# A two-layer dense mixture of experts in split fp16: the second product of seven experts by seven quarter products, its sums kept in DRAM

**Trace summary.** The page is one execution under the profiler, slowest core; times in us unless marked ns, Lnnn a source line. Parts: engine busy times, 40 slices in busy tenths (PEclk is TensorE's granted clock), DMA queues, the critical chain, the costliest instruction groups (busy, mean ns, idle before and its releaser), DMA issues.

```text
span 2022.7 us, 46297 instructions
## 1 busy us (share of the span) xinstructions
PE 1977.6 (98%) x19498; PEld 1436.0 (71%) x19498; DVE 1208.6 (60%) x1733; ACT 729.2 (36%) x1214; POOL 298.0 (15%) x261
## 2 busy tenths in 40 slices
PE   7999998999999999999999999999999999899998
PEld 6888865667777777767677777677777776577675
DVE  6888866657566555655565565566555555644433
ACT  5666433323333333332333333333333333222221
POOL 0663435202001100200020020002000000221110
PEclk9999999999999999999999999999999999899999
DMA  7233221032333234234322433432245541731700
GB/s 211 62 71 71 96 97 59 24 121 77 112 127 139 80 118 159 90 112 137 122 97 84 165 108 121 139 121 97 82 167 175 219 166 69 301 129 37 285 19 8
DMA packets 122187, 236.39 MB, mean 117 GB/s; under 512 B 62326, under 2 KB 64758, under 8 KB 120704
## 3 DMA queue, kind: packets, MB, share of 16 engines
q1 hardware_dynamic: 107712, 161.46, 23.2%
q10 hardware_dynamic: 10272, 62.53, 9.1%
q0 software_dynamic: 4000, 9.45, 1.4%
HBM read 183.99 MB, written 53.08 MB: 117 GB/s over the span
## 4 chain that ended last, share of the span: by engine, by line
PE 89%; issue 3%; POOL 2%; DVE 2%; DMA 1%; SPq 1%; ACT 1%; POOLq 0%; DVEq 0%
PE ps L896 34%; PE ps L869 29%; PE ps L1062 6%; PE ps L1046 4%; PE ps L773 3%; PE ps L788 3%; PE ps L1048 2%; PE ps L832 2%; PE ps L752 2%; POOL arena L647 1%; POOL arena L641 1%; PE ps L761 1%; DMA arena<-in_moe_w_dram 1%; DMA arena<-in_k_dram 1%; PE ps L737 1%
## 5 line engine op out<-in xcount | busy, mean ns | idle before, releaser
L896 PE MATMUL ps<-arena 128*128 128x512 f16 x3456 | 794.2, 379 | 8.4 <-DVE arena L1573 8.4
L869 PEld LDWEIGHTS ps<-arena 128*128 128x128 f16 x10584 | 613.7, 98 | 62.7 <-issue 2.6
L869 PE MATMUL ps<-arena 128*128 128x128 f16 x10584 | 634.0, 219 | 2.7 <-issue 2.1
L896 PEld LDWEIGHTS ps<-arena 128*128 128x128 f16 x3456 | 328.5, 98 | 350.9 <-DVE arena L1573 8.9
L1199 ACT ACTIVATE arena<-arena 128x512 f16<-128x512 f32 x189 | 119.1, 630 | 505.1 <-DVE arena L1580 505.1
L1467 DVE SCALAR_TENSOR_TENSOR arena<-arena,wsc 128x1024 f16<-128x1024 f32 x145 | 191.6, 1344 | 65.5 <-ACT arena L1126 62.0
L1580 DVE SCALAR_TENSOR_TENSOR arena<-ps,arena 128x512 f32<-128x512 f32 x189 | 130.6, 691 | 142.0 <-PE ps L869 141.8
L581 POOL PARTITION_ALL_REDUCE wm<-wg x32 | 13.0, 408 | 1119.3 <-DVE wg L1444 954.6
L1586 DVE SCALAR_TENSOR_TENSOR arena<-arena 128x512 f16<-128x512 f32 x189 | 134.4, 724 | 51.3 <-ACT arena L1199 46.8
L1444 DVE TENSOR_REDUCE wg<-arena 128x1 f32<-128x1024 f32 x128 | 147.1, 1210 | 29.8 <-DMA arena<-in_moe_w_dram 25.1
L1191 ACT ACTIVATE arena<-ps 128x512 f32<-128x512 f32 x189 | 110.0, 591 | 139.6 <-PE ps L869 139.6
(11 more groups left out here) (219 smaller groups left out, 1899.7 us busy)
## 6 DMA issues: line engine op xcount, KB each, us to landing
arena<-in_moe_w_dram SPq DMA_DIRECT2D x32, 2048.0 KB, 9.2
arena<-x_sums ACTq DMA_DIRECT2D x63, 896.0 KB, 4.9
split_weights<-arena SPq DMA_DIRECT2D x64, 512.0 KB, 3.2
arena<-split_weights SPq DMA_DIRECT2D x8, 4096.0 KB
arena<-in_q_dram SPq DMA_DIRECT2D x16, 288.0 KB, 3.6
arena<-in_k_dram SPq DMA_DIRECT2D x16, 288.0 KB, 3.9
arena<-in_v_dram SPq DMA_DIRECT2D x2, 2304.0 KB, 12.8
x_sums<-arena ACTq DMA_DIRECT2D x3, 1536.0 KB, 5.3
```

Source lines behind the costliest of these rows:

```text
L869: last = pe.matmul(o[:, 128 * a:128 * a + 128], wq[slot][:, k, sw, c, 128 * a:128 * a + 128], xb[:, blk % 3, at:at + 128], start=(a == 0 a ...
L896: last = pe.matmul(ps[:, Y_PS + tt, :], hbuf[:, odd, sh, tt, f, :], w2[slot][:, sw, D * f:D * f + D], start=(f == 0 and (sh, sw) == (0, 0) ...
```

**Timings so far.**

| engine | busy us | share of the span |
|---|---|---|
| PE (TensorE) matmul | 1977.6 | 98% |
| PEld (weight load, overlaps PE) | 1436.0 | 71% |
| DVE | 1208.6 | 60% |
| ACT | 729.2 | 36% |
| POOL (GpSimd) | 298.0 | 15% |

**Task.**

```python
N, D, E, F = (2304, 512, 8, 1024)
def _moe_ref(x, w_gate, w1, w2):
    logits = x @ w_gate
    P = np.exp(logits - logits.max())
    for _ in range(8):
        P /= P.sum(1, keepdims=True) + 1e-09
        P /= P.sum(0, keepdims=True) + 1e-09
        P *= N / E
    out = np.zeros((N, D), dtype=np.float32)
    for e in range(E):
        h = np.maximum(x @ w1[e], 0.0)
        ye = h @ w2[e]
        out += P[:, e:e + 1] * ye
    return out
```

**Patch.** For experts 1 to 7 the second layer too is made of seven chained products of quarters, 12 matmuls of 256 columns each (84 in a block). Its token sums are made per block on GpSimd from the quarters of the hidden layer; ACT and DVE cut seven operands (A11, A12, A22, S1 to S4) into high and low halves, `hq`. The weights of the second layer are cut in 7 pieces, three of them after four sums on GpSimd. Each quarter product is added into `acc` by DVE (256 columns of one tile). The space for this comes from `acc`, which now has two blocks and passes through DRAM: each block is loaded before and stored after it is added to, for every expert. The order of the first layer's products, the steps of the weight jobs and of the loads change with it.

```diff
-        acc = view(O_ACC, NT * D, f32).rearrange("p (j d) -> p j d", j=NT)
+        acc = view(O_ACC, 2 * BT * D, f32).rearrange("p (u t d) -> p u t d", u=2, t=BT)
+        hq = view(O_H, 7 * 2 * 512, f16).rearrange("p (k s n) -> p k s n", k=7, s=2)
...
-            return [(n, k, 7, "A", e + 1, 0, 0), (n + 1, k + 7, 4, "A", e + 1, 1, 3),
-                    (n + 2, k + 11, 4, "B", e, 0, 5), (n + 3, k + 15, 4, "B", e, 1, 7)]
+            return [(n, k, 7, "A", e + 1, 0, 2), (n + 1, k + 7, 7, "A", e + 1, 1, 12),
+                    (n + 2, k + 14, 4, "B", e, 0, 22), (n + 3, k + 18, 4, "B", e, 1, 30)]
...
+        HI_AT = {7: {2: (0,), 3: (1, 2), 5: (3, 4), 6: (5,), 7: (6,)}, 4: {2: (0,), 3: (1,), 5: (2, 3)}}
+        LO_AT = {7: {3: (0, 1), 4: (2,), 5: (3,), 6: (4,), 7: (5, 6)}, 4: {3: (0, 1), 5: (2, 3)}}
+        TSUM_AT = {3: (0, 1), 4: (2, 3)}
...
-        ORDER = {0: (1, 5), 1: (2, 6), 2: (3, 7), 3: (4,)}
+        ORDER = {0: (1, 5), 1: (6, 2), 2: (7, 3), 3: (4,)}
+        ORDER2 = {0: (1, 2), 1: (6, 5), 2: (7, 3), 3: (4,)}
...
+            def token_sums(n, odd):
+
+                a11, a12, a22 = (sum_of(name, odd) for name in ("A11", "A12", "A22"))
+                s1, s3 = sum_of("S1", odd), sum_of("S3", odd)
+                pool.wait_ge(relu_done, 3 * n + 2)
+                pool.wait_ge(part_read, 4 * n + 4)
...
+                pool.tensor_tensor(s1, a22, s3, ALU.add)\
...
+                pool.tensor_tensor(s3, a11, s3, ALU.subtract)\
...
+                pool.tensor_tensor(a11, a11, s1, ALU.subtract)\
...
+                pool.tensor_tensor(a12, a12, a11, ALU.add)\
...
+                            if k == 0 and not (first and par == 0):
+                                token_sums(NB * e + blk - NB, (par + blk) % 2)
...
+                            if at == 1:
+                                across(wm[:, :], wg[:, :], RMAX, wmax_done, n + 1, wall_done)
+                            if pieces == 7 and at in TSUM_AT:
+                                weight_sums(we, m, k0, TSUM_AT[at])
...
+            def product2(e, blk, ub, q, slot):
...
+                if q in (5, 6, 7, 3, 4):
+                    pe.wait_ge(q_read, 7 * n + Q_TURN[{5: 2, 6: 1, 7: 6, 3: 5, 4: 7}[q]])
+                pe.wait_ge(part_lo, 7 * n + HQ_TURN[name])
+                o = Y2[q]
+                m = 0
+                for c in range(4):
+                    for sh, sw in ((0, 0), (0, 1), (1, 0)):
+                        last = pe.matmul(o, hq[:, HQ[name], sh, 128 * c:128 * c + 128], wq2[slot][:, k, sw, c, :],
+                                         start=(m == 0 and q in (1, 2)), stop=(m == 11), skip_group_check=True)
+                        m += 1
+                last.then_inc(q_done, 1)
...
+            def high(n, name, odd):
...
+                act.activation(hq[:, HQ[name], 0, :], sum_of(name, odd), ACT.Copy)\
+                   .then_inc(part_hi, 1)
...
+            def store_acc(blk, ub, odd):
...
+                act.dma_start(x1_v[(blk - 1) % NB], acc[:, 1 - odd, :, :]).then_inc(acc_out[1 - odd], 16)
+
+            def load_acc(c, par, blk, odd, final):
...
+                act.dma_start(acc[:, 1 - odd, :, :], x1_v[(blk + 1) % NB]).then_inc(acc_in[1 - odd], 16)
...
+            def low(n, name, odd):
+
+                dve.wait_ge(part_hi, 7 * n + HQ_TURN[name])
+                dve.tensor_tensor(hq[:, HQ[name], 1, :], sum_of(name, odd), hq[:, HQ[name], 0, :], ALU.subtract)\
+                   .then_inc(part_lo, 1)
...
+            def add_product(c, par, blk, q):
...
+                dve.wait_ge(q_done, 7 * n + Q_TURN[q])
+                tt, d = Y2_TO[q]
+                j = BT * blk + tt
+                to = acc[:, odd, tt, 256 * d:256 * d + 256]
+                dve.scalar_tensor_tensor(out=to, in0=Y2[q], scalar=wt[:, j:j + 1], in1=to, op0=ALU.mult, op1=ALU.add)\
+                   .then_inc(q_read, 1)
```

More of the change, by code:

```diff
@@ L142, in moe_attention_kernel @@
         kvst = take(2 * 2 * 128).rearrange("p (x s c) -> p x s c", x=2, s=2)
+        xq = take(2 * S).rearrange("p (u n) -> p u n", u=2)
         assert at[0] <= O_RAW
@@ L392, in moe_attention_kernel, with quarter, sum_of, row_turn @@
         H2_PS = ps[:, 1:5, :].rearrange("p (h b) (s k n) -> p h b s k n", h=2, s=2, k=2)
[L394 to L399, removed]
+        def quarter(m, at):
+            half, f = at
+            n = 512 if m == 0 else 256
+            return rawq[m][:, half, :, n * f:n * f + n]
+        SUM_C11, SUM_C22, SUM_C12, SUM_A21, SUM_S1 = (0, 1), (2, 3), 4, 5, 6
+        SUM_OF = {"S1": (6, 6), "S3": (5, 5), "S2": (0, 1), "S4": (4, 4), "A22": (2, 3), "A11": (0, 1), "A12": (4, 4)}
+        def sum_of(name, odd):
+            return sums[:, SUM_OF[name][odd], :]
+        def row_turn(j):
+            return 7 * (NB * (E - 2) + j // BT) + (6, 7)[j % BT]
         X_SUM = {3: 0, 0: 1, 2: 2, 1: 3}
@@ L503, in load_expert @@
             def load_expert(e):
+                sp.wait_ge(w2_in, 16 * e)
                 sp.dma_start(ring[:, e % RING, :, :], wsplit_dram[e]).then_inc(w2_in, 16)
-                sp.wait_ge(w2_in, 16 * (e + 1))
-            def weights(c, first, last):
-                for par in range(2):
[L509 to L515, removed]
@@ L532, in _, with load_first, moves @@
-            experts(sp, weights)
-            store_x1(12, NT)
+            def load_first(m):
+                if m == 0:
+                    for u in range(2):
+                        sp.wait_ge(stage_out[u], 16 * WP * (E - 1))
+                    sp.wait_ge(q_done, 7 * NB * (E - 2))
+                if m == 3:
+                    sp.wait_ge(first_in, 16 * 3)
+                sp.dma_start(ring[:, 0, m, :], wsplit_dram[0, :, m, :]).then_inc(w2_in if m == 3 else first_in, 16)
+            def moves(c, first, last):
+                for par in range(2):
+                    e = 2 * c + par
+                    final = last and par == 1
+                    for blk in range(NB):
+                        for k in range(STEPS):
+                            job, at = job_at(e, final, blk, k)
+                            if job and job[3] == "B":
+                                for g in LO_AT[4].get(at, ()):
+                                    store_split(job, g)
+                            for job in jobs(e, final):
+                                if job[6] - 2 == STEPS * blk + k:
+                                    load_job(job)
+                            if final and k == 2 and 4 <= blk < 8:
+                                load_first(blk - 4)
@@ L540, in _ @@
             sp.wait_ge(table_ready, 2)
-            sp.wait_ge(x1_out, 16 * NT)
+            for u in range(2):
+                sp.wait_ge(acc_out[u], 16 * NB * E // 2)
             load_expert(RING - 1)
@@ L647, in x_sums, with weight_sums @@
                     pool.tensor_tensor(a[:, dst, :, :], a[:, p, :, :], a[:, q, :, :], op).then_inc(xs_sum, 1)
[L649 to L654, removed]
+            def weight_sums(e, m, k, some):
+                done = 4 * (2 * (e - 1) + m)
+                for i in some:
+                    dst, p, q, op = QSUMS[m][i]
                     if i != 1:
@@ L665, in jobs_of @@
                     e = 2 * c_ + par
[L666 to L672, removed]
-                        for _, what, m in order:
-                            if what == "job":
-                                across(wm[:, :], wg[:, :], RMAX, wmax_done, todo[m][0] + 1, wall_done)
-                            elif what == "xsum":
-                                x_sums(m // 4, m % 4)
-                            elif what == "wsum":
-                                weight_sums(todo[0][4], todo[0][1], (m,))
-                            else:
-                                across(sk[:, 8:16], sk[:, 16:24], RADD, sk_red, m + 2, sk_all)
[L682 to L686, removed]
@@ new lines, in jobs_of @@
+                    for blk in range(NB):
+                        for k in range(STEPS):
+                            sl = STEPS * blk + k
+                            if k == 0 and not (first and par == 0):
+                                token_sums(NB * e + blk - NB, (par + blk) % 2)
+                            if first and par == 0:
+                                if sl < 12:
+                                    x_sums(sl // 4, sl % 4)
+                                if k == 0 and sl >= SK0:
+                                    across(sk[:, 8:16], sk[:, 16:24], RADD, sk_red, (sl - SK0) // 4 + 2, sk_all)
+                            job, at = job_at(e, last and par == 1, blk, k)
+                            if job is None:
+                                continue
+                            n, k0, pieces, kind, we, m, b0 = job
+                            if at == 1:
+                                across(wm[:, :], wg[:, :], RMAX, wmax_done, n + 1, wall_done)
+                            if pieces == 7 and at in TSUM_AT:
+                                weight_sums(we, m, k0, TSUM_AT[at])
```

(165 more changed lines are left out.)

405 lines of the change are left out of this document (193 added, 212 removed).

**Forecast.** The prediction took TensorE as the limit of the dense stretch (197.9 of 200 us busy). 2025 less 74 for smaller matmul work plus 20 for waits gave 1971 us, 8 in 10 between 1948 and 2003.

**Outcome.** The kernel now needs 18.9% more time.

The changed kernel took 2409.2 us (median of 4 runs, 2401.39 to 2411.88) where the kernel before took 2024.3: a ratio of 1.1895, 95% interval 1.1864 to 1.1927. It was forecast 1971 us, between 1948 and 2003.

A forecast was written before the change was run, and what follows sets the result against it.

The forecast's parts named there:

- TensorE's work: Second layer, chained experts: 84 matmuls of 256 columns replace 48, block 9.2 us instead of 10.4, 74 us less over 63 blocks.
- The step that failed: Chain from first layer's last product to sixth operand: relu, three sums, halves, about 6 us, beside some 10 us of other products.
- Waits of 15 to 20 us in all: TensorE waits about 2 us in one or two blocks of each expert, where two weight sums precede the token-sum chain.
- the whole forecast gain: Whole kernel: 74 us less matmul work and 20 us added, taking 2025 to 1971 us; faster was given 0.88.
- DVE's added work: Per block: four more low halves, seven smaller additions for two, more weight cuts; +5.3 us, 16.5 of 18.6 us.
- The strongest way named to the other side: DVE, 89% filled, in order behind ACT and GpSimd, sets the pace: block 20.3 us, 2060 us; slower overall 0.09.
- The traffic of the sums through DRAM stays hidden: Sums moved through DRAM for each block were claimed to stay hidden, with no time added for them.

**Why the prediction was wrong.**

**The main cause.** GpSimd changed its code 56 times in the dense stretch instead of 12, between an all-reduce (the largest weight across partitions) and ordinary instructions. A change to an all-reduce took 5.6 to 6.1 us where nothing hid it, a change back 6.8 to 8.4, and the engine shows no work meanwhile. Before, it had 28 all-reduces and 24 sums of weights there, and most of the all-reduces followed each other; the change put four token sums into every block, and so an ordinary instruction on both sides of each all-reduce. The token sums feed an operand, the operand's high half stands on ACT ahead of a copy that frees a bank of PSUM, and TensorE waited 221 us for that copy, where all waits of the first layer had come to 2.7. With the 28 all-reduces of the later experts replaced by plain additions, which leaves out the maximum across partitions, the kernel took 2174.4 us instead of 2409.2: 235 us, more than half of the 459 us by which it misses 1950 us, the time before less the 74 us that smaller matmul work was to save.

**TensorE's work: right.** 84 matmuls of 256 columns in place of 48 of 512 were put at 109 ns each, 74 us less in all. In the trace after, 24 of them start 2.62 us before the next product (1010.98 to 1013.60), 109 ns each. With the changes of code left out and the weight and token sums on 8 columns, TensorE was busy 1193 us from 470 us to the end of the dense layers, 38 of them at half clock; at full clock that is about 1175, an estimate, where 1245 - 74 = 1171 was to be expected. In the changed kernel the same work took another 104 us, and an estimated 80 of them are the price of the stops in clock: 169 us of it ran at 0.50. Behind a wait of 13.27 us, 48 matmuls took 5.30 us instead of 2.84. The forecast had no term for this.

**The step that failed.** The chain through the token sums (relu, sums, high and low half) was put at "about 6 us, for which some 10 us of other products are there", and so all but hidden. The four sums themselves were sized nearly right (1.45 to 1.55 us each, forecast 1.33). But the chain was taken to begin when its input was ready, with at most two weight sums ahead of it, and GpSimd's changes of code had no term. In the trace, the first token sum starts 13.5 us after the relu on average in 20 of the 63 blocks, and 1.1 us in the others. The trace before held the sign. Of two all-reduces there, the first followed a sum, and DVE had finished its input at 876.8 us; the second, with no ordinary instruction in between, started 0.2 us after its input:

```profile
882.75 0.39 POOL L581 PARTITION_ALL_REDUCE wm<-wg  x1 [41.03 <-issue]
916.50 0.37 POOL L581 PARTITION_ALL_REDUCE wm<-wg  x1 [33.36 <-DVE wg L1444]
```

The first started 5.95 us after its input, and its idle time ended in "issue". Nothing waited for it then, so it cost nothing.

**Waits of 15 to 20 us in all: too small by far.** TensorE is idle for 354 us of the dense stretch. The weight sums, which the forecast saw as the only thing ahead of the chain, were worth 71 us (2338.5 us with them alone on 8 columns), of the size of the whole forecast gain.

**DVE's added work, +5.3 us a block to 16.5 of 18.6: near the mark by luck.** Its busy time in the dense stretch rose by 351 us, 5.6 a block. But a block got three more low halves, not four: there were four already. Each took 0.959 us, where 0.75 was forecast: the 271 that overlapped none of GpSimd's sums took 0.684, the 170 that did 1.397. Additions took 0.476 us (0.48 forecast). DVE still did not set the pace, busy 67% of the dense stretch. The strongest way named to the other side, DVE as the limit at 2060 us, was therefore also the wrong one: it had the direction but another mechanism. The token sums cost by themselves too: with neither changes of code nor full weight sums the kernel took 2115.9 us, and with the token sums on 8 columns as well 2045.1, 71 less.

**"The traffic of the sums through DRAM stays hidden": not quite.** DVE stood 74.0 us for raw weights, 25.1 before; a load landed after 11.7 us, 9.2 before. From the same 2115.9 us, loading only a quarter of each weight brought 58 us. Whether the new traffic of the sums or the shorter time between two weight jobs makes the loads late was not separated.

**Moving the changes of code.** With a small all-reduce put ahead of each wait for the maximum and a small addition behind it, and nothing left out, the kernel took 2321.2 us: 88 of the 235 us. DVE's wait for the maximum fell from 90.3 to 3.6 us. The changes back stayed ahead of the token sums, and the other 147 us came back only where GpSimd did not change its code at all. A kernel that keeps the maximum and the token sums on different engines was not tried. What the small token sums and the small loads would give together was not tried, and none of the kernels tried was faster than the one before.

**What to carry to other kernels.**

Before work is given to an engine that looks idle, look at which kinds of instruction will now alternate on it, and at gaps of its before "issue" in the trace at hand: a hidden cost off the critical path becomes a wait of TensorE as soon as the path runs through that engine. Follow a chain over every engine's order, with what stands ahead of each link, and not by its own durations. Where four engines hand each block round in order, a delay on one reaches TensorE soon: in the block shown, two changes of code, 13.3 us, stood behind an idle stretch of 13.27 us, which then cost clock as well.

**What the runs showed of the hardware.**

- A change of GpSimd's code from ordinary instructions to an all-reduce took 5.6 to 6.1 us in the 16 places where nothing hid it (1085.6 to 1091.2 is one), and back 6.8 to 8.4 us in 27 of 28 (1091.6 to 1099.3). In those 16 it began 0.4 us after the wait ahead of it was over; in the other 12 it began 0.2 us after the previous instruction and ran beside the wait. Putting a small instruction of the coming kind ahead of the wait moved it: DVE's wait for the maximum went from 90.3 to 3.6 us.
- DVE's low halves, with both inputs in SBUF, slow down beside GpSimd's sums, from 0.684 to 1.397 us on average and at worst to 2.85; the additions, with one input in PSUM, do not (0.476 free, 0.474 beside them). In the timeline of the changed kernel, two low halves beside weight sums took 5.21 us:

```profile
1046.55 5.56 POOL L687 TENSOR_TENSOR arena<-arena 128x1024 f32<-128x1024 f32 x2
...
1047.46 5.21 DVE L1705 TENSOR_TENSOR arena<-arena 128x512 f16<-128x512 f32 x2
```

  The Trainium skill, "SBUF — State Buffer", section Who interferes with whom, says that a DVE instruction with two SBUF inputs contends with a GpSimd instruction that reads SBUF, and that one with at most one SBUF input, outside the 2-port perf modes, does not; the traces agree, with the numbers above.
- TensorE's granted clock, 1.00 before it, was 0.69 on average over an idle stretch of 13.1 us, and 0.50 for the 5.3 us of work behind it.
